# The gate's weights folded into SoLU's down projection, and routing one slot sooner

## The edit

w_gate is no longer applied to x2. w_out times w_gate is worked out inside attention (`fold`, on PE from a second copy of w_out that the host turns), scaled by g_ln, split, and stored as eight more columns in front of w_out. A down product is then 520 columns wide, in two banks of 260, and its first eight columns are the logits. The turning of x2 and the gate matmuls go. Places are found for tile i-1 instead of i-2 and sent one slot sooner. The last tile's down product runs one bank after the other, and routing of that tile starts from the first bank.

```diff
# SoluStart.up: place matmuls sit ahead of the third pass, for the tile before
             if n == 2:
+                if positions is not None:
+                    positions(i - 3)
                 pe.wait_ge(self.xs_lo_done, i + 1)
-            if n == 1 and positions is not None:
-                positions(i - 4)
...
# attention, SP, after load_v(1) and the load of g_ln
+            sp.dma_start(w_gate[:, :, :], a["w_gate"].rearrange("(c p) e -> p c e", p=P)).then_inc(fold_in, 16)
+            sp.dma_start(wout_t, a["w_out_t"].rearrange("(c p) f -> p c f", p=P)).then_inc(fold_in, 16)
             for j in range(2):
                 load_dense(j)
...
# attention, DVE, once
+            def scale_folded():
+                dve.wait_ge(fold_out, 1)
+                dve.wait_ge(g_in, 16)
+                V.tensor_tensor(folded[:, :, :], folded[:, :, :], g_col[:, :].unsqueeze(2).to_broadcast([P, FC, E]),
+                                ALU.mult).then_inc(fold_step, 1)
...
# attention, PE, in weighted(g): FOLD_FROM = 6, FC = 8, KC = 4
+                if FOLD_FROM <= g < FOLD_FROM + FC:
+                    fold(g - FOLD_FROM)
...
+            def fold(f):
+                if f == 0:
+                    pe.wait_ge(fold_in, 32)
+                for c in range(KC):
+                    mm(fold_ps[:, f, :], wout_t[:, c, P * f:P * (f + 1)], w_gate[:, c, :], start=c == 0,
+                       stop=c == KC - 1)
...
# SoLU, PE
             def down(i):
                 pe.wait_ge(lnt_lo_done, i + 1)
-                if not below(i, 1):
+                if not below(i, 1) and not turned_early(i):
                     pe.wait_ge(x2_out, i)
...
-                    if c == FC // 2 and not below(i, 1):
-                        gate(i - 1)
...
                     for x, w in ((hi, 0), (hi, 1), (lo, 0)):
-                        ins = mm(x2_ps[:, :], x[:, c, :], wout[w][:, c, :], start=n == 0, stop=n == 3 * FC - 1)
+                        for b in range(2):
+                            ins = mm(x2_bank(i)[:, b, :], x[:, c, :], wout[w][:, c, HALF * b:HALF * (b + 1)],
+                                     start=n == 0, stop=n == 3 * FC - 1)
...
+            def last_down():
+                i = NT - 1
+                pe.wait_ge(lnt_lo_done, NT)
+                hi, lo = lnt_of(i)
+                for b in range(2):
+                    n = 0
+                    for c in range(FC):
+                        if b == 0 and c == FC // 2:
+                            positions(i - 1)
+                        if b == 1 and c == FC - 2:
+                            positions(i)
...
             def slot(i, s, n):
                 if not below(i, 1) and not turned_early(i):
-                    start.turn_ln(pe, i, ln)
+                    turn_ln(i)
                 if exists(i + 2):
-                    start.up(pe, i + 2, s, positions if not below(i, 2) else None)
-                else:
+                    start.up(pe, i + 2, s, positions if not below(i, 1) else None)
+                elif at(i, NT - 1):
                     positions(i - 2)
-                if not below(i, 1):
-                    turn_x2(i - 1, 1 - s)
+                    last_down()
+                    return
                 down(i)

             tiles_of(pe, NT, slot)
-            positions(NT - 2)
-            turn_x2(NT - 1, (NT - 1) % 2)
-            gate(NT - 1)
-            positions(NT - 1)
...
# SoLU, DVE: order within a slot
             def slot(i, s, n):
+                routed = not below(i, 1)
+                if routed and not turned_early(i):
+                    pick_expert(i - 1, 1 - s)
                 dve.wait_ge(lnt_hi_done, i + 1)
...
-                if not below(i, 2):
-                    weight_rows(i - 2, s, n - 1)
-                    place_rows(i - 2, s)
+                if routed and not turned_early(i):
+                    weight_rows(i - 1, 1 - s)
                 if exists(i + 1):
-                    start.normalise(dve, i + 1, 1 - s, e_sb[:, :, :], z[:, :, :], ln[:, :, :])
+                    early = routed and not turned_early(i)
+                    start.normalise(dve, i + 1, 1 - s, e_sb[:, :, :], z[:, :, :], ln[:, :, :],
+                                    (lambda: place_rows(i - 1, 1 - s)) if early else None)
...
# SoLU, ACT, last tile
+            def last_x2_out(s):
+                halves = x2[s][:, 0:WIDE].rearrange("p (b n) -> p b n", b=2)
+                act.wait_ge(last_half, 1)
+                act.wait_ge(stored[s], 16 * (NT // 2 - 1))
+                nc.scalar.activation(halves[:, 0, :], x2_bank(NT - 1)[:, 0, :], ACT.Copy).then_inc(x2_out, 1)
+                gate_exps(NT - 1, s)
+                act.wait_ge(x2_full, NT)
+                nc.scalar.activation(halves[:, 1, :], x2_bank(NT - 1)[:, 1, :], ACT.Copy).then_inc(last_rest, 1)
```

More of the change, by code:

```diff
@@ L32, in const_layout @@
     at, out = 0, {}
-    for name, width in (("identity", P), ("before", P), ("cluster_rank", n_clusters),
-                        ("expert_rank", n_experts), ("tile_bit", n_experts * tiles_per_expert)):
+    for name, width in (("identity", P), ("cluster_rank", n_clusters), ("expert_rank", n_experts),
+                        ("tile_bit", n_experts * tiles_per_expert), ("before", P)):
         out[name] = (at, width)
@@ L58, in __init__ @@
         self.lnt_ps = psum("lnt_ps", [P, 2, 512])
-        self.one_ps = [psum(f"one_ps{s}", [P, 512]) for s in range(2)]
+        self.one_ps = psum("one_ps", [P, 2, 512])
         self.xs_hi_done, self.xs_lo_done = sem("xs_hi_done"), sem("xs_lo_done")
@@ L92, in top, with normalise @@
                                      negate=True).then_inc(self.top_done, 1)
-    def normalise(self, dve, i, s, e_sb, z, ln):
+    def normalise(self, dve, i, s, e_sb, z, ln, meanwhile=None):
         V, den, stats, mv, root, step = self.nc.vector, self.den, self.stats, self.mv, self.root, self.step
@@ L112, in normalise @@
         chain(V.tensor_scalar(root[:, 0:1], mv[:, 1:2], 1e-6, None, ALU.add))
+        if meanwhile is not None:
+            meanwhile()
         dve.wait_ge(self.root_done, i + 1)
@@ L143, in turn_ln, with attention @@
         ins.then_inc(self.lnt_full, 1)
-def attention(nc, a, x_t, win, wout, start, consts, const_at, x2_dram):
+def attention(nc, a, x_t, win, wout, wout_logits, start, consts, const_at, x2_dram):
     qT, kT, v_rows, cent = a["qT"], a["kT"], a["v"], a["cent"]
@@ L162, in attention @@
     PIECES = 2 * a["w_in"].shape[0] // P
+    E = a["w_gate"].shape[1]
+    KC, FC = DM // P, FF // P
+    FOLD_FROM = T
+    FOLD_X = 2
     with ExitStack() as ctx:
@@ L202, in attention @@
         empty_row = sb("empty_row", [P, DM + 2], F32)
+        w_gate = sb("w_gate", [P, KC, E], F32)
+        folded = sb("folded", [P, FC, E], F32)
+        wout_t = x_t[:, FOLD_X:, :].rearrange("p n s -> p (n s)")[:, 0:KC * FF].rearrange("p (c f) -> p c f", c=KC)
         s_ps = start.h_ps
         t_ps = [start.lnt_ps[:, i, :] for i in range(2)]
-        pv_ps, misc = start.one_ps
+        pv_ps, misc = (start.one_ps[:, i, :] for i in range(2))
         misc16 = misc[:, :].bitcast(BF16)
+        fold_ps = pv_ps[:, 3 * D:3 * D + FC * E].rearrange("p (f e) -> p f e", e=E)
         first_e, first_z = (dense_raw[r][:, :].rearrange("p (b n) -> p b n", n=512) for r in range(2))
@@ L246, in dense_piece, with dense_raw_piece @@
             c = 2 * (j - PIECES // 2)
-            return wout[part][:, c:c + 2, :].rearrange("p c n -> p (c n)")
+            return wout[part][:, c:c + 2, :]
+        def dense_raw_piece(j):
+            raw = dense_raw[j % 2][:, :]
+            return raw if j < PIECES // 2 else raw.rearrange("p (c n) -> p c n", n=DM)
         def dense_steps(j):
@@ L327, in _ @@
             load_qk(0)
-            sp.dma_start(consts[:, :], a["consts"]).then_inc(const_in, 16)
+            sp.dma_start(consts[:, :], a["consts"][:, 0:consts.shape[1]]).then_inc(const_in, 16)
             load_qk(1)
@@ L499, in weighted_out @@
                     act.wait_ge(norm_step, NORM * (h - 1))
+                if g == FOLD_FROM + FC - 1:
+                    copy(folded[:, :, :], fold_ps).then_inc(fold_out, 1)
                 copy(pv_sb[h % 2][:, t, :], pv_ps[:, 0:3 * D]).then_inc(pv_out, 1)
@@ L659, in _ @@
                         invert(h)
+                    if g == FOLD_FROM + FC + LAG:
+                        scale_folded()
             start.top(dve, 0, 0)
@@ L808, in expert_piece, with raw_piece @@
     c = 2 * (j - PIECES_OF_W)
-    return w[1][part][:, c:c + 2, :].rearrange("p c n -> p (c n)")
+    return w[1][part][:, c:c + 2, :]
+def raw_piece(raw, w, j):
+    return raw[:, :] if j < PIECES_OF_W else raw[:, :].rearrange("p (c n) -> p c n", n=w[1][0].shape[2])
 def load_expert_piece(sp, a, raw, e, j):
@@ L834, in solu_block @@
     KC, FC, NB, NT = start.KC, start.FC, start.NB, start.NT
-    DM = wout[0].shape[2]
     E = a["w_gate"].shape[1]
+    WIDE = wout[0].shape[2]
+    DM, HALF = WIDE - E, WIDE // 2
```

(101 more changed lines are left out.)

80 lines of the change are left out of this document (38 added, 42 removed).

## What the kernel has to compute

```python
# attention: 16 heads of 768 x 64, keys masked to the query's cluster, softmax, times v
x = attn_out.transpose(0, 2, 1, 3).reshape(1536, 512)
# SoLU
h = x @ w_in                                     # 512 -> 1024
z = h * softmax(h)
ln = (z - mean(z)) / sqrt(var(z) + 1e-6) * g_ln
x2 = ln @ w_out                                  # 1024 -> 512
# experts
logits = x2 @ w_gate                             # 512 -> 8
e = argmax(logits); weight = softmax(logits)[e]
# tokens take places of their expert in order; each expert holds up to 384
out = weight * (relu(x2 @ w1[e]) @ w2[e])
```

## Baseline

| | |
|---|---|
| median of 3 runs | 663.67 us (661.95 to 664.12) |
| the profiled execution | 665.97 us, its span 664.1 us |
| busy share of the span | PE 93%, PEld 84%, DVE 67%, ACT 56%, POOL 42% |
| granted TensorE clock | 0.982 of full speed on average, 0.77 from 440 to 450 us, 0.50 from 450 to 461 us |
| attention | to about 293 us |
| SoLU | to about 451 us, last down matmul begins at 442.28 us |
| experts | first expert matmul begins at 461.61 us |

### Its profile

The page is one execution under the profiler, slowest core; times in us unless marked ns, Lnnn a source line. Parts: engine busy times, 40 slices in busy tenths (PEclk is TensorE's granted clock), DMA queues, the critical chain, the costliest instruction groups (busy, mean ns, idle before and its releaser), DMA issues. The chain is left out here.

```text
span 664.1 us, 12958 instructions
## 1 busy us (share of the span) xinstructions
PE 619.4 (93%) x4511; PEld 556.5 (84%) x4511; DVE 446.1 (67%) x890; ACT 373.2 (56%) x778; POOL 276.9 (42%) x242
## 2 busy tenths in 40 slices
PE   2999999999999999999999999873999999999994
PEld 2899999999999999877778888763998989988993
DVE  4588888888888888477677757731655526556620
ACT  2488888888888898522422342221455535555520
POOL 4447777777878777548343111111021010220111
PEclk9999999999999999999999999995999999999998
DMA  5586576767666740057000000005886456766400
GB/s 143 138 231 181 155 194 164 197 163 197 160 185 155 189 109 4 1 165 280 17 17 32 16 16 17 32 33 166 314 273 217 153 192 196 251 219 214 148 22 14
DMA packets 45063, 92.45 MB, mean 139 GB/s; under 512 B 10559, under 2 KB 12735, under 8 KB 44993
## 3 DMA queue, kind: packets, MB, share of 16 engines
q1 hardware_dynamic: 42112, 85.21, 44.2%
q0 software_dynamic: 2880, 6.31, 2.5%
HBM read 53.71 MB, written 18.91 MB: 109 GB/s over the span
## 5 line engine op out<-in xcount | busy, mean ns | idle before, releaser
L593 DVE TENSOR_TENSOR p_lo<-lnt_ps,p_hi 128x384 f16<-128x384 f32 x192 | 104.1, 550 | 22.4 <-ACT p_hi L460 20.8
L460 ACT ACTIVATE p_hi<-lnt_ps 128x384 f16<-128x384 f32 x192 | 91.7, 489 | 35.3 <-PE lnt_ps L712 34.3
L588 DVE TENSOR_REDUCE neg_max<-h_ps 128x1 f32<-128x768 f32 x96 | 91.4, 952 | 19.3 <-PE h_ps L701 19.2
L1303 POOL DMA_INDIRECT out<-x_t,info x24 | 26.7, 1111 | 177.2 <-ACT x_t L1312 132.4
L701 PE MATMUL h_ps<-KK,QQ 128*128 128x384 f32 x384 | 93.6, 367 | 3.9 <-DMA KK<-mask_rows 3.9
L725 PE MATMUL one_ps<-v_cut,p_hi 128*128 128x192 bf16 x576 | 95.4, 246 | 0.7 <-ACT pv_sb L460 0.7
L712 PE MATMUL lnt_ps<-consts,p_exp 128*128 128x128 f32 x576 | 92.7, 280 | 1.1 <-DVE p_lo L593 0.2
L484 ACT ACTIVATE p_exp<-h_ps,neg_max 128x768 f32<-128x768 f32 x96 | 86.6, 902 | 5.6 <-DVE neg_max L588 5.6
L728 PE MATMUL one_ps<-v_cut,p_lo 128*128 128x128 bf16 x576 | 79.5, 219 | 0.0
L712 PEld LDWEIGHTS lnt_ps<-consts,p_exp 128*128 128x128 f32 x576 | 69.6, 148 | 11.2 <-issue 3.7
L701 PEld LDWEIGHTS h_ps<-KK,QQ 128*128 128x128 f32 x384 | 64.7, 195 | 4.1 <-issue 4.1
(11 more groups left out here) (205 smaller groups left out, 1571.7 us busy)
## 6 DMA issues: line engine op xcount, KB each, us to landing
w_raw<-in_w SPq DMA_DIRECT2D x40, 512.0 KB, 4.6
x_t<-in_w SPq DMA_DIRECT2D x24, 512.0 KB, 4.4
x_sorted<-empty_row SPq DMA_DIRECT2D x24, 257.0 KB, 5.3
QQ<-qk_hi SPq DMA_DIRECT2D x32, 192.0 KB, 3.2
KK<-qk_hi SPq DMA_DIRECT2D x32, 192.0 KB, 3.6
x_t<-x_sorted SPq DMA_DIRECT2D x24, 256.0 KB, 4.8
qk<-in_qT SPq DMA_DIRECT2D x16, 192.0 KB, 4.3
qk<-in_kT SPq DMA_DIRECT2D x16, 192.0 KB, 5.1
```

The lines of the kernel that those rows point to most:

```text
L460: return nc.scalar.activation(out, in_, ACT.Copy, **kw)
L588: V.tensor_reduce(neg_max[:, g % PB:g % PB + 1], both(s_ps[g % 2]), AX.XY, ALU.max, negate=True).then_inc(max_done, 1)
L593: V.tensor_tensor(p_lo[g % PB][:, TH * i:TH * (i + 1), :], t_ps[i][:, 0:HALF].rearrange("p (k q) -> p k q", q=P), p_hi[g % PB][:, TH * i:T ...
L1303: nc.gpsimd.indirect_dma_start(a["out"], bass.IndirectOffsetOnAxis(ap=info[:, g, 0:1].bitcast(U32), axis=0), y[b][:, :], None, bounds_chec ...
```

## Expected

The prediction took PE to set the pace in SoLU's middle slots. From 663.7 us it took 11 off SoLU's body and 7 off the tail, and added 6 for attention: 652 us, 8 in 10 between 645 and 659.

## Timing with the edit

Run time stayed within half a per cent, up by 0.38%.

The changed kernel took 665.82 us (median of 20 runs) against 663.5 us for the kernel before (20 runs); the ratio is 1.0038, 95% interval 1.0026 to 1.005. It is slower by 0.4%, where 652 us had been forecast. One of its 20 runs, in the slow state, took 1538.42 us; the ratio leaves it out, and without it the median is 665.75 us. The profiled execution took 667.22 us with a span of 665.4 us, against 665.97 and 664.1 us before.

What follows compares the result with a forecast made beforehand.

Steps and rivals of the forecast that it cites:

- SoLU's body, 11 us less: SoLU's slots on PE: gate and x2 turns removed save 14 us, split down tiles add 2, last two slots take 1 off.
- DVE's longer chain: SoLU's middle slots: pick, lnt_lo and normalise on DVE, busy 13.75 of 20 us, would still fit the shorter slot.
- The tail, 7 us less: After SoLU's last down matmul: of 8 us up to the last send, nearly all runs under second-bank matmuls, about 1 left.
- The load, 0 to 3 us of stall: Attention: 2.1 MB of w_out_t take 9 us at 238 GB/s ahead of head 2's moves, stalling 0 to 3 us.
- the sum's 6 us for attention: Attention's cost in the forecast sum, 6 us added; folds were put at 5 to 6 us, load stall at 0 to 3.
- The folds on PE, 5 to 6 of 7 us showing: Attention: 8 folds of about 0.85 us on PE, 7 us, part hidden as ends are modelled; 5 to 6 us show.
- The way to slower that the prediction named: 9 us DMA and 7 us fold show whole, DVE keeps SoLU's slots; 673 us. Slower by over 0.3%: chance 0.04.

## Looking back

### Why the prediction was wrong

The forecast was 652 us: 11 us off SoLU's body, 7 us off its tail, 6 us onto attention. The measured time was 665.82 us, 2.3 us above the kernel before.

**The main cause is the load of w_out_t, issued as one block of 2 MB ahead of the queries and keys of head 3.** With the two loads alone added to the kernel before, and nothing done with them, it took 672.43 us, 8.2 us more than the 664.2 us of the kernel before beside it. With only the folds moved, twelve steps later, and the load left in its place, the changed kernel still took 665.13 us. With the load cut into four pieces spread over four heads, and the folds moved behind them, it took 657.28 us.

Point by point. Attention runs in 96 steps, six to a head; what is "lost" in a step is how much later its score matmuls begin than in the kernel before, beyond the lag of the step ahead of it.

- *SoLU's body, 11 us less: right.* From the turn of the first ln to that of the last it went from 145.1 to 134.5 us, 10.6 less, and a middle slot from 13.41 to 12.28 us. PE stayed busy for 20.00 of 20 us there, so DVE's longer chain did fit.
- *The tail, 7 us less: right.* From the turn of the last ln to the last send it went from 19.1 to 12.2 us, 6.9 less, although the copy of the first bank still waits 2.76 us for an earlier send to leave its buffer.
- *The load, 0 to 3 us of stall: this step failed.* The transfer was priced rightly, 9 us, and took 9.1 us. But it was argued with the moves of head 2 as the first work behind the block, and the sum's 6 us for attention are filled by the folds, with next to nothing for a stall. The first work behind the block that anyone waits for is the load of head 3's queries and keys, needed sooner. In the kernel before, POOL already waited 2.65 us for that load and PE took its result 1.8 us after it was ready; the block pushed it back by 8.7 us (7.0 us where the load was alone, with 5.12 us of PE's waiting). PE waited 6.75 us, the granted clock stood at its 1.2 GHz level from 44 to 53 us and at 2.4 GHz again from 54 us on, and in all 8.9 us were lost in one step, 7.2 us where the load was alone, and 0.7 us more in the next. The Trainium skill says on the page DMA: Bandwidth & Descriptors, section "Queues, rings and completion order", that each engine consumes descriptors in ring order. The trace agrees: the keys, issued 2.35 us after the block, kept POOL waiting until 45.98 us.
- *The folds on PE, 5 to 6 of 7 us showing: right.* With the load in pieces, where no stall lies among them, the eight steps with folds cost 5.8 us. The full price is 0.89 us a fold, 7.1 us in all: that is what a second round of the same folds cost per step when every fold was done twice. So the first round did find some room on a PE shown 98% busy, 1.3 us of it, and a second round found none.
- *What was not in the sum.* Two stalls on DVE came with the folds. One operation of one_hot (the marks of each query's cluster), 0.25 us by the median, took 3.36 us beside POOL's scaling of q and its subtraction of w_in; the two steps where that lies lost 3.4 us beyond their folds. A stretch like it lies in each of the four kernels with single folds, and in neither kernel without folds. The scaling of the folded columns on DVE delays p_lo, the low part of the attention weights, and PE waits 1.40 us for that. The Trainium skill says on the page SBUF — State Buffer, section "SBUF: two separate sides", that a DVE operation with two SBUF inputs and a GpSimd operation that reads SBUF exclude each other for a whole instruction. The trace agrees for the subtraction: both inputs of one_hot lie in SBUF, and it ended 0.1 us after the subtraction in all four kernels. For POOL's scaling of q it agrees only in part: in the kernel before, a one_hot pair that began 0.27 us into a scaling of 2.12 us was done after 1.08 us, before the scaling was (POOL's times are rough).

So attention paid 18.8 us instead of 6 (20.1 less 1.3 by which this execution had started sooner). Three items of it were not in the sum, 9.6 us for the load's stall with its low clock, 3.4 us for the stall of one_hot and 1.4 us at the scaling: 14.4 us, against the 13.8 us by which the forecast missed. That split takes the folds at the 5.8 us of the kernel with four pieces. The gains of 17.5 us were real and all of them were spent there. The way to slower that the prediction named, load and folds both whole with SoLU's slots kept at their length by DVE, came true for the load alone, which came through nearly whole.

What stays open: with the loads two heads later and the folds behind them the kernel took 659.96 us, where 652 to 656 us had been expected; the block stalls the next head at its new place too (2.65 us), and a shorter stall of one_hot lies among its folds. No run kept one_hot clear of POOL in a kernel with single folds, so what that stall is worth, and that the folds bring it about, is read from the steps and not tested by a change.

### What to carry to other kernels

Before a load is added ahead of others on a queue, find what stands right behind it and how long before its use that lands today: here 1.8 us of slack, with a wait on that very load in the trace of before, met a block of 2 MB that took 9.1 us. Cut such a load into pieces and put each where the next item has time; the same bytes then cost PE 0.73 us of waiting. Work moved from one stage into another is priced by the stage that takes it, and there not by PE alone: eight folds cost 5.8 us on PE and 1.5 to 4.8 us more where DVE then met POOL.

### What the runs showed of the hardware

- A wait of PE costs more than its length when the granted clock falls with it: in the changed kernel 6.75 us of waiting made 8.9 us of lag, and with the loads alone 5.12 us made 7.2, with the clock at 0.50 in the stretch from 44 to 48 us of both. With the loads and folds two heads later 2.38 us of waiting made 2.65 us of lag, and the clock stayed at 1.00.
- Two matmuls of 260 columns cost little more than one of 512. In a middle slot of SoLU a pair follows a pair after 0.24 us in the changed kernel, where a single one followed another after 0.23 us; 24 pairs took 5.76 us, and 24 single ones 5.77 us, with a slower first one (0.32 us) in each half. Timeline of the changed kernel, then of the kernel before:

```profile
378.31 0.40 PE L1188 MATMUL one_ps<-w_out_hi,lnt_hi 128*128 128x260 f32 x2
378.55 0.40 PE L1188 MATMUL one_ps<-w_out_lo,lnt_hi 128*128 128x260 f32 x2
```

```profile
377.19 0.39 PE L1120 MATMUL one_ps<-w_out_lo,lnt_hi 128*128 128x512 f32 x1
377.42 0.39 PE L1120 MATMUL one_ps<-w_out_hi,lnt_lo 128*128 128x512 f32 x1
```

- Small DVE operations on SBUF can stretch more than tenfold beside POOL: one_hot, 0.25 us by the median, took up to 3.36 us in the changed kernel and 3.81 us with the load in four pieces, against 0.95 us at most in the kernel before.
